# Fused attention and two MLP layers: the first half tile's sum of g in PSUM, another order of weight pieces and chunk loads, first states copied by ScalarE

**Profiler page.** How to read it: one execution, slowest core, us unless ns; L and a number is a source line. 1 busy time by engine, 2 the same in 40 slices (tenths; PEclk the granted TensorE clock), 3 DMA queues, 4 the chain that set the end, 5 groups by cost and what they waited for, 6 DMA issues and landing times.

```text
span 1030.3 us, 23692 instructions
## 1 busy us (share of the span) xinstructions
PE 993.3 (96%) x10376; PEld 815.7 (79%) x10376; DVE 578.1 (56%) x827; ACT 518.7 (50%) x923; POOL 47.9 (5%) x44
## 2 busy tenths in 40 slices
PE   4598999999999999999999999999999999999998
PEld 3588899778777877777878888888888888888886
DVE  6588978667766767676744453533433333333332
ACT  2554365544545453545355675645444445444543
POOL 6840000000000000000000000000000000000000
PEclk9999999999999999999999999999999999999999
DMA  9233032030203201220206010000000001000000
GB/s 349 83 126 139 4 140 79 32 140 21 89 2 140 78 32 49 93 78 33 94 1 214 1 31 31 24 9 31 31 31 1 31 31 31 31 1 0 31 1 31
DMA packets 24695, 61.71 MB, mean 60 GB/s; under 512 B 2449, under 2 KB 6929, under 8 KB 24593
## 3 DMA queue, kind: packets, MB, share of 16 engines
q1 hardware_dynamic: 24592, 60.20, 16.2%
HBM read 50.76 MB, written 9.44 MB: 58 GB/s over the span
## 4 chain that ended last, share of the span: by engine, by line
PE 91%; DVE 5%; issue 2%; DMA 1%; ACT 1%; SPq 0%; ACTq 0%; DVEq 0%
PE down_banks L514 39%; PE up_bank L514 28%; PE g_banks L514 17%; PE y_bank L514 5%; DVE att L938 2%; DMA att<-kT_dram 1%; PE y_bank L570 1%; DVE att L921 1%; PE y_bank L632 1%; DVE scratch L1040 0%; DVE att L950 0%; DVE state L1001 0%; DVE r_nat L971 0%; DVE r_nat L967 0%; ACT att L741 0%
## 5 line engine op out<-in xcount | busy, mean ns | idle before, releaser
L514 PE MATMUL down_banks<-g_hi,wout_lo 128*128 128x512 f32 (+1 forms) x624 | 246.1, 394 | 0.0
L741 ACT CAST g_hi<-scratch 128x512 fp32r<-128x512 f32 (+1 forms) x208 | 122.4, 589 | 231.8 <-PE down_banks L514 123.5
L514 PE MATMUL down_banks<-g_hi,wout_hi 128*128 128x512 f32 (+1 forms) x624 | 236.0, 378 | 0.0
L514 PE MATMUL down_banks<-g_lo,wout_hi 128*128 128x512 f32 (+1 forms) x624 | 235.9, 378 | 0.0
L1016 DVE TENSOR_TENSOR g_lo<-scratch,g_hi 128x512 fp32r<-128x512 f32 (+1 forms) x208 | 135.5, 651 | 109.1 <-ACT g_hi L741 107.3
L514 PE MATMUL up_bank<-x_hi,win_lo 128*128 128x512 f32 (+1 forms) x480 | 182.0, 379 | 1.3 <-DVE x_lo L1021 1.3
L514 PE MATMUL up_bank<-x_hi,win_hi 128*128 128x512 f32 (+1 forms) x480 | 179.3, 374 | 0.0
L514 PE MATMUL up_bank<-x_lo,win_hi 128*128 128x512 f32 (+1 forms) x480 | 179.2, 373 | 0.0
L514 PEld LDWEIGHTS down_banks<-g_hi,wout_lo 128*128 128x128 f32 x624 | 117.9, 189 | 24.5
L514 PEld LDWEIGHTS down_banks<-g_hi,wout_hi 128*128 128x128 f32 x624 | 118.2, 189 | 23.2
L514 PEld LDWEIGHTS down_banks<-g_lo,wout_hi 128*128 128x128 f32 x624 | 118.4, 190 | 19.9
(11 more groups left out here) (86 smaller groups left out, 1050.4 us busy)
## 6 DMA issues: line engine op xcount, KB each, us to landing
att<-rT_dram SPq DMA_DIRECT2D x12, 512.0 KB, 4.3
att<-kT_dram SPq DMA_DIRECT2D x12, 512.0 KB, 5.8
att<-wT_dram SPq DMA_DIRECT2D x12, 512.0 KB, 6.5
r_nat<-rN_dram SPq DMA_DIRECT2D x12, 384.0 KB, 6.8
k_nat<-kN_dram SPq DMA_DIRECT2D x12, 384.0 KB, 7.9
att<-vN_dram SPq DMA_DIRECT2D x12, 384.0 KB, 7.0
x_dram<-r_nat SPq DMA_DIRECT2D x18, 256.0 KB, 2.4
ynat<-x_dram SPq DMA_DIRECT2D x6, 768.0 KB, 4.2
```

What stands on the lines that cost most here:

```text
L514: return nc.tensor.matmul(out, lhsT, rhs, start=start, stop=stop, **kw)
L741: return nc.scalar.copy(out, in_)
```

**Old kernel.**

| engine | busy us | share of the span |
|---|---|---|
| PE (TensorE matmul) | 993.3 | 96% |
| PEld (weight load) | 815.7 | 79% |
| DVE (VectorE) | 578.1 | 56% |
| ACT (ScalarE) | 518.7 | 50% |
| POOL (GpSimd) | 47.9 | 5% |

**Computes.**

```python
# r, k, v, w: (4, 8, 768, 48); u: (8, 48); float32
for t in range(S):                         # linear attention with decay, per batch and head
    y[:, :, t] = r_t @ (state + (u * k_t) outer v_t)
    state = w_t[:, None] * state + k_t outer v_t
x = y as (3072, 384)                       # tokens x channels
h = x @ w_in                               # layer 1, w_in 384 x 2048
g = where(h >= 1, h, where(h <= -1, 0, (h + 1) ** 2 / 4))
x = g @ w_out                              # w_out 2048 x 384
h = x @ w2_in                              # layer 2
g = where(h > 0, h, exp(min(h, 0)) - 1)
out = g @ w2_out
```

**Patch.** The 28 weight pieces get another order: the first six w_out pieces stand ahead of the last quarter of w_in, whose three pieces go one after another through one staging place, that of qbuf. There are 13 places in place of 14, and w_out's pieces from the ninth on use two places in turn. qbuf is free for this because in slots 0 to 15 the second term of g and the sum g are written into the up matmul's own PSUM bank; the next user of the bank then waits for g_lo. ScalarE casts 13 pieces, not 16, before the block copies of the first levels, and VectorE makes one of the two last copies. Chunk 1's arrays are loaded one by one, each when the last reader of its place is done, and no more as a group after the first states. The states of chunk 0 are copied by ScalarE, no more by VectorE.

```diff
+W1_IN = [[("in", k, q) for k in range(KT)] for q in range(FF // WQ)]
+W1_OUT = [("out", f, 0) for f in range(FT)]
+W1_PIECES = W1_IN[0] + W1_IN[1] + W1_IN[2] + W1_OUT[0:6] + W1_IN[3][0:1] + W1_OUT[6:8] + W1_IN[3][1:2] + \
+            W1_OUT[8:10] + W1_IN[3][2:3] + W1_OUT[10:]
+STAGE = [2 if kind == "in" and q == 3 else q * KT + j if kind == "in" else 9 + j % 4 if j < 8 else 11 + j % 2
+         for kind, j, q in W1_PIECES]
+NSTAGE = 13
+EARLY_PIECES = 13
...
+        def in_first_half(F):
+            c, _, h = SLOTS[F]
+            return c == 0 and h == 0
         def q_of(F):
+            if in_first_half(F):
+                return up_out(F)
+            return qbuf[:, 0:TH] if SLOTS[F][0] == 0 else qbuf
+        def sum_of(F):
+            return up_out(F) if in_first_half(F) else act_of(F)
...
 @@ sync: the order of the loads
+            load(ident_d, ident[:, :], ident_in)
+            load_pieces(range(9, 13))
             load_channels(1)
-            load(ident_d, ident[:, :], ident_in)
-            load_pieces(range(9, len(W1_PIECES)))
-            load_group(1, 0)
-            sp.wait_ge(w1_lo_ready, last_in_v + 1)
+            load_pieces(range(13, 17))
+            sp.wait_ge(rk_updated[0], NL)
+            sp.wait_ge(decay_ready[0], decays_after(0, NL - 2))
+            load(rT[1, 0], r_[0], rk_in[0])
+            load(wT[1, 0], w_[0], w_in[0])
+            load_pieces(range(17, 20))
+            sp.wait_ge(kt_filled, 2)
+            load(kT[1, 0], k_[0], rk_in[0])
+            sp.wait_ge(w1_lo_ready, W1_PIECES.index(W1_OUT[5]) + 1)
             load(vN[0, 1], v_[1], v_in[1])
+            load_pieces(range(20, 23))
+            sp.wait_ge(ds_filled, B)
+            load(vN[1, 0], v_[0], v_in[0])
+            load_pieces(range(23, len(W1_PIECES)))
             for g in range(2):
-                load_natural(1, g)
-            load_group(1, 1)
+                load_natural_r(1, g)
+            sp.wait_ge(rk_updated[1], NL)
+            sp.wait_ge(decay_ready[1], decays_after(0, NL - 2))
+            load(rT[1, 1], r_[1], rk_in[1])
+            load(wT[1, 1], w_[1], w_in[1])
+            sp.wait_ge(kt_filled, B)
+            load(kT[1, 1], k_[1], rk_in[1])
+            for g in range(2):
+                load_natural_k(1, g)
+            load(vN[1, 1], v_[1], v_in[1])
...
 @@ gpsimd
-            lo_of_weights(9)
-            pool.wait_ge(w1_lo_ready, 10)
             nc.gpsimd.memset(a_[1], 0.0).then_inc(scores_zeroed[1], 1)
-            for i in range(10, 14):
+            for i in range(9, 13):
                 lo_of_weights(i)
             times_bonus(1)
...
 @@ tensor: up(F)
-                    if F >= 2:
+                    if F >= 2 and in_first_half(F - 2):
+                        pe.wait_ge(glo_ready, F - 1)
+                    elif F >= 2:
                         pe.wait_ge(bank_read, F - 1)
...
 @@ scalar
-                    for parity in range(2):
+                    for parity in range(1 if (k, g) == (0, 0) else 2):
+                        copy(*last_level(k, g, parity)).then_inc(masked[g], 1)
...
+            def first_state(b):
+                act.wait_ge(state_zeroed, b // 2 + 1)
+                act.wait_ge(ds_filled, 2 * b + 2)
+                ...
+                for a in range(2):
+                    ps, es = slice(a * PAD, (a + 1) * PAD), slice(a * D, (a + 1) * D)
+                    last = copy(s[ps, :, es], ds[ps, :, :])
+                last.then_inc(state_ready, 1)
...
-                    act.wait_ge(w1_lo_ready, NIN)
+                    act.wait_ge(w1_lo_ready, KT)
...
+                if F in (1, 2):
+                    first_state(F - 1)
+                for k, b in rows_begun(F - 1):
+                    if k == 0:
+                        first_state(b)
...
 @@ vector
-                nc.vector.scalar_tensor_tensor(out=act_of(F), in0=act_of(F), scalar=1.0, in1=q_of(F),
+                nc.vector.scalar_tensor_tensor(out=sum_of(F), in0=act_of(F), scalar=1.0, in1=q_of(F),
                                                op0=ALU.min, op1=ALU.add).then_inc(g_ready, 1)
...
-                if F in (1, 2):
-                    next_state(0, F - 1)
                 for k, b in rows_begun(F - 1):
-                    next_state(k, b)
+                    if k > 0:
+                        next_state(k, b)
...
             for l in range(NL):
+                if l == NL - 1:
+                    dve.wait_ge(masked[0], masked_after(0, NL - 2))
+                    dve.wait_ge(g_filled[0], NFILL)
+                    nc.vector.tensor_copy(*last_level(0, 0, 1)).then_inc(masked[0], 1)
                 update(0, 0, l)
```

More of the change, by code:

```diff
@@ L128, in build @@
         staging = [scratch[:, i, :] for i in range(3)] + [a_[1][:, i * TOK:(i + 1) * TOK] for i in range(3)] + \
-                  [ynat_flat[:, m * TOK:(m + 1) * TOK] for m in range(KT)] + [a_[1][:, 3 * TOK:4 * TOK]] + \
+                  [ynat_flat[:, m * TOK:(m + 1) * TOK] for m in range(KT)] + \
                   [v_[1][:, i * DM:(i + 1) * DM] for i in range(2)] + \
@@ L244, in act_of @@
             return act_buf[F % 2][:, 0:TH] if SLOTS[F][0] == 0 else act_buf[F % 2]
+        def in_first_half(F):
+            c, _, h = SLOTS[F]
+            return c == 0 and h == 0
         def q_of(F):
-            c = SLOTS[F][0]
-            return qbuf[:, 0:TH] if c == 0 else qbuf
+            if in_first_half(F):
[3 more added lines that the diff above has]
+            return up_out(F) if in_first_half(F) else act_of(F)
         def g_of(buf, F):
@@ L334, in odd_steps, with last_level @@
             return r.rearrange("p (s n two m) -> p s n two m", s=2, two=2, m=2 ** l)[:, :, :, 1, :]
+        def last_level(k, g, parity):
+            products = product_banks(k, g, NL - 1)[parity * HALF:(parity + 1) * HALF, :, 0:GP // 2 * PAD]
+            later = a_[g][0:HALF, :].rearrange("p (a j t s) -> p a j t s", a=2, j=GP, s=2)[:, :, parity::2, :, 1]
+            return later, products.rearrange("p a (j t) -> p a j t", t=PAD)
         def steps_of_half(g, n, h):
@@ L349, in load_group, with load_natural_r @@
                     sp.dma_start(dst[g], src[k, g]).then_inc(done[g], 16)
-            def load_natural(k, g):
+            def load_natural_r(k, g):
                 if k > 0:
-                    sp.wait_ge(ds_filled, 2 * B if k == 1 else (k - 1) * 2 * B + B)
                     sp.wait_ge(diagonal_ready[g], k)
@@ L357, in load_natural, with load_natural_k @@
                 load(rN[k, g], r_nat[:, 2 * g:2 * g + 2, :].rearrange("p b n -> p (b n)"), nat_in[g])
+            def load_natural_k(k, g):
+                if k > 0:
+                    sp.wait_ge(ds_filled, 2 * B if k == 1 else (k - 1) * 2 * B + B)
                 load(kN[k, g], k_nat[:, 2 * g:2 * g + 2, :].rearrange("p b n -> p (b n)"), nat_in[g])
+            def load_natural(k, g):
+                load_natural_r(k, g)
+                load_natural_k(k, g)
             def store_tile(c):
@@ L398, in _ @@
             load_pieces(range(6, 9))
+            load(ident_d, ident[:, :], ident_in)
+            load_pieces(range(9, 13))
             load_channels(1)
-            load(ident_d, ident[:, :], ident_in)
-            load_pieces(range(9, len(W1_PIECES)))
-            load_group(1, 0)
-            last_in_v = max(i for i in range(len(W1_PIECES)) if STAGE[i] in (10, 11))
-            sp.wait_ge(w1_lo_ready, last_in_v + 1)
+            load_pieces(range(13, 17))
[7 more added lines that the diff above has]
+            sp.wait_ge(w1_lo_ready, W1_PIECES.index(W1_OUT[5]) + 1)
             load(vN[0, 1], v_[1], v_in[1])
+            load_pieces(range(20, 23))
+            sp.wait_ge(ds_filled, B)
+            load(vN[1, 0], v_[0], v_in[0])
+            load_pieces(range(23, len(W1_PIECES)))
             for g in range(2):
-                load_natural(1, g)
-            load_group(1, 1)
+                load_natural_r(1, g)
[8 more added lines that the diff above has]
+            load(vN[1, 1], v_[1], v_in[1])
             for c in range(NC - 2):
@@ L493, in _ @@
             diagonal_output(0)
-            lo_of_weights(9)
-            pool.wait_ge(w1_lo_ready, 10)
             nc.gpsimd.memset(a_[1], 0.0).then_inc(scores_zeroed[1], 1)
-            for i in range(10, 14):
+            for i in range(9, 13):
                 lo_of_weights(i)
             times_bonus(1)
-            for i in range(14, 20):
-                lo_of_weights(i)
-            for i in range(20, 26):
+            for i in range(13, 23):
                 lo_of_weights(i)
             diagonal_output(1)
-            for i in range(26, len(W1_PIECES)):
+            for i in range(23, len(W1_PIECES)):
                 lo_of_weights(i)
@@ L649, in up @@
                 if c == 0 and h == 0 and f % 4 == 0:
-                    pe.wait_ge(w1_lo_ready, KT * (f // 4 + 1))
+                    pe.wait_ge(w1_lo_ready, W1_PIECES.index(W1_IN[f // 4][-1]) + 1)
                 for k in range(KT):
@@ L666, in down @@
```

(20 more changed lines are left out.)

**Forecast.** The prediction took the first 140 us to be bound by the chain of levels across TensorE, VectorE and ScalarE. Its terms, 2.9 + 2.0 + 1.2 + 3.3 - 0.9 = 8.5 us, gave 1021.1 us, range 1018.0 to 1025.0.

**After the run.** About level: a run takes 0.39% less time than it did.

The kernel after the change took 1027.04 us (median of 7 runs, 1025.16 to 1029.76), the kernel before beside it 1030.62 us (median of 7, 1029.06 to 1033.38): ratio 0.9961, 95% interval 0.9943 to 0.9979. It is faster, by 3.6 us, where 8.5 us were forecast.

A forecast was written before the change was run, and what follows sets the result against it.

The forecast's parts named there:

- Attention starts earlier: Before the first attention matmul: ScalarE's block copies end sooner, so attention starts near 29.6 us, 2.9 us gained.
- The sum of g in PSUM, the states on ScalarE, less time below full clock: First 140 us: sum in PSUM and copies on ScalarE save 1.0 + 1.0 us, less idling at clock 0.68 saves 1.2 us.
- The keys of chunk 1's second group asked for earlier: 100 to 110 us: keys asked for some 8 us earlier no longer hold up TensorE; 2.7 us plus 0.6 us of clock.
- ScalarE's stall on the pieces, and the up matmul's wait for g_lo: Late pieces through two staging places may stall ScalarE, and the next up matmul waits for g_lo; 0.9 us charged.
- the way to a slower kernel: Two-place round trip overruns slot and ScalarE's idle 2 us, over 1 us lost in eight slots: 1032 us; slower, chance 0.03.

**Why the prediction was right in direction and wrong in size.**

The kernel became 3.6 us faster, from 1030.62 to 1027.04 us, where 8.5 us were forecast and a time of 1025.0 us at most. Another 1.1 us of the miss is the base: the forecast counted from 1029.56 us, the median of three runs, and seven gave 1030.62 us. The main cause of the missing gain is a stall of ScalarE on weight pieces, because the late pieces go round only two staging places. With five more staging places for them, and one array's load moved behind them, the changed kernel took 1023.33 us, 3.7 us less, and none of ScalarE's waits for pieces was left.

The steps are judged by the lead: how much earlier than in the kernel before a slot begins, read from one profiled execution of each kernel.

- **Attention starts earlier, 2.9 us.** ScalarE should be done with the block copies in time when fewer and earlier pieces are ahead of them. Right: the first attention matmul starts at 29.37 us, 3.1 us before, and 2.4 us of it are left at slot 0.
- **The sum of g in PSUM, the states on ScalarE, less time below full clock, 3.2 us.** Right in total: the lead grew by 3.0 us from slot 0 to slot 3. No run took the three parts apart, so only their sum can be called right. The sum of g took 0.42 us where it had taken 1.23 us beside GpSimd, and the stretch of 50 to 60 us at a granted clock of 0.68 had 1.00. The Trainium skill, page "SBUF — State Buffer", section "Who interferes with whom", says that a VectorE instruction with two SBUF inputs contends with a GpSimd instruction that reads SBUF. The trace agrees. With one input in PSUM the sum takes 0.42 us beside GpSimd, as it did in SBUF in slot 2 of the kernel before, when GpSimd was idle. The decay products in the next instruction, with both inputs in SBUF, stay at 1.17 us where they take 0.69 us when GpSimd is idle.
- **The keys of chunk 1's second group asked for earlier, 3.3 us.** Right in the mechanism: the 3.1 us wait is gone, and the lead grew by 4.0 us up to slot 16. Of this 1.0 us was given back by slot 18: from 100 us on VectorE is the busy engine (9.96 us of ten), and TensorE waits 1.7 us for its output rows, where it had waited 0.5 us in the kernel before. So 2.9 us stayed. Alone on the kernel before, this part was worth 2.9 us at slot 18 of one trace, but only 1.4 us by the medians (ratio 0.9988, 0.9978 to 0.9998).
- **ScalarE's stall on the pieces, and the up matmul's wait for g_lo, charged at 0.9 us together.** This step failed, in its price. The lead fell by 4.4 us, from 5.46 us at slot 3 to 1.06 us at slot 9; with five more places it rose there by 1.1 us, and by the medians that kernel is 3.7 us faster. TensorE's waits for g_lo, 0.9 us in two, are gone too with more places, so they followed from the stall. I had seen the two places used in turn and named them as the way to a slower kernel, but priced them against ScalarE's idle time of about 2 us a slot. That idle time is a wait for g inside the chain of VectorE, ScalarE and TensorE, and the casts stand ahead of the next g_hi, so a stall beyond it reaches TensorE: in this trace VectorE waited up to 4.0 us for g_hi. What I had not added up is what comes into the round besides the cast and the low part. One piece's load took 5.71 us, behind 0.9 MB of chunk arrays issued just before it (3.14 us of wait on ScalarE). And GpSimd, which waited 2.65 us for VectorE's diagonal sums and then made the output (1.48 us), took up the low part of the next piece 1.7 us after its cast. The price put on that slower kernel, 1032 us, does not follow either: a loss that eats all of 8.5 us gives 1029.6 us.

Three sources were changed one at a time. With three of the late pieces ahead of the chunk arrays in the queue, one array moved behind the last piece, and still two places, the kernel took 1024.86 us (2.2 us back). With GpSimd's diagonal output behind the low parts it took 1025.78 us (1.3 us back, not clear of noise). With more places it took 1023.33 us (3.7 us back). That the short round turns each delay into a wait of ScalarE is shown by the last: GpSimd's low part is still 1.7 us late there, the piece that had waited is still issued behind the arrays, and ScalarE waits for no piece. How the loss divides between queue and GpSimd is not shown. The two gains at two places add up to 3.5 us, but the first edit only moved the delay to another piece, and the second brought a new wait of 1.2 us on TensorE. Both edits together, with two places, were not tried, so they may do as well as more places.

A sum with 4.4 us in place of 0.9 us gives 2.9 + 3.2 + 3.3 - 4.4 = 5.0 us. With the 2.4 us that stood at slot 0 and the 2.9 us that stayed of the keys the traces give 2.4 + 3.0 - 4.4 + 0.4 (slots 9 to 14) + 2.9 (slots 14 to 18) = 4.4 us (rounded), which holds up to slot 80. The remaining 0.8 us down to the measured 3.6 us is within what single executions of one kernel differ by (after: 1025.16 to 1029.76 us). The same holds for every lead: with more places it is 10.1 us in the traces and 7.4 us by the medians. So with the stall gone, 7.4 us of the forecast 9.4 us before the charge are there, and where the other 2 us are is open.

**What to carry to other kernels.**

When a staging ring (places that are used in turn) is made shorter, add up one full round (cast, low part, issue, everything ahead in the load queue, landing, and what the freeing engine does in between) and compare it with the time until the same in-order engine needs the next piece; slack that the engine shows in the old trace is no reserve if its next instruction feeds the critical chain. A lead read slot by slot at one recurring instruction shows where a gain is lost, also when the end shows only the net. A removed wait is worth less than its length when another engine is nearly as late: here 3.1 us of wait went, and TensorE then waited 1.2 us more for VectorE.

**What the runs showed of the hardware.**

In layer 2 the program is the same in all these kernels and TensorE waits for nothing, yet the slot takes one of two times for the whole layer. From the first pass of ScalarE in slot 112 to that in slot 207 before has 622.25 to 1019.59 us, 4.183 us a slot; after has 618.10 to 1017.26 us, 4.202 us. The three kernels made from after ran at 4.183 us in their profiled executions, the kernel with the keys alone at 4.202 us. Over 95 slots it is 1.8 us, and with the last slots of layer 1 it takes the lead of after from 4.45 us to 2.33 us. The granted clock is 1.00 in both from 600 to 1000 us. Both profiled executions at 4.202 us were the slowest of their kernels' runs (1029.76 us of seven, 1031.83 us of ten). That speaks for the execution, but one profile of each kernel can't show whether the pace goes with it or with the program, nor what sets it; it stays open, and it limits what differences under 2 us can say.
